# The down-projection from seven block products, with its output computed transposed and turned

## The diff under test

The down-projection becomes a product of 2x2 blocks with seven products, 8 steps each (`STEPS` = 56 a group), for two halves of the outputs `m`. The weights are now the stationary operand and the activations move, so the sums come out transposed (outputs x tokens) and TensorE turns them (`turn_out`). The quads of `w_out` are mixed like those of `w_in`: 16 rounds on GpSimd instead of 8. Three sums of activations are made in place in `act_f` by accumulating DMAs that GpSimd issues, the fourth by a subtraction of VectorE; some quads and activations carry a minus sign. GpSimd also makes the four mixes of the next group's tokens. Block sums go to `h_sum`, `y_out` and `kept_rows`, are combined by VectorE, turned and placed; the first half of a group's tokens is scattered after the second, in the next group.

```diff
 COMB_BUFS, HI_BUFS, ACT_BUFS, ROW_BUFS, FIRST_BUFS, MIX_BUFS = 3, 2, 3, 4, 6, 2
-OUT_PIECES = DM * FF // P // PIECE
-FPP = PIECE // DM
-GROUP_PIECES = PAIRS_F + 2 * OUT_PIECES
+COMBS = 2 * PAIRS_F
+ROUNDS = 4
+STEPS = PRODUCTS * PAIRS_F
+SPP = PIECE // QUAD
+OUT_PIECES = STEPS // SPP
+GROUP_PIECES = PAIRS_F + OUT_PIECES
...
-NEXT_X = {2: (P1, 0), 4: (P5, 1), 6: (P6, 1), 7: (P3, 3), 9: (P7, 0), 10: (P2, 2), 12: (P4, 1)}
-NEXT_MIX = {3: (1, 1, 1, 0), 5: (2, 1, 3, 1), 8: (3, 0, 1, 0), 11: (4, 1, 2, 1)}
-SPLITS = 2 * PAIRS_F + 2 * OUT_PIECES
+NEXT_X = {4: (P1, 0), 9: (P5, 1), 14: (P6, 1), 18: (P3, 3), 23: (P7, 0), 28: (P2, 2), 33: (P4, 1)}
+SPLITS = 2 * PAIRS_F + OUT_PIECES
+OPERAND = {P1: (0, 0), P5: (0, 1), P6: (0, 1), P3: (1, 1), P7: (0, 0), P2: (1, 0), P4: (0, 1)}
+SUMMED = {P5: 1, P6: 2, P4: 3}
+MIX_AT = {17 + 2 * kk: kk for kk in range(PAIRS_F)}
+SUMS = len(SUMMED)
+NEGATED = P3
+KEEP_AT = {10: P1, 18: P5, 26: P6, 42: P7}
+ADD_AT = {34: P3, 43: P7, 50: P2}
+PLACED = (P3, P7, P2, P4)
+TURN_AT = {37: 0, 45: 1, 53: 2}
+PLACE_AT = {41: 0, 49: 1}
+PLACE_OF = {P3: (1, 0), P7: (1, 1), P2: (0, 0), P4: (0, 1)}
...
+        down_bank = {P1: ps_Z, P5: ps_Y, P6: ps_Z, P3: ps_Y, P7: ps_Z, P2: ps_X, P4: ps_Y}
+        ps_turned = [quad(6), quad(7)]
...
+                    product, half = divmod(k - PAIRS_F, 2)
+                    first, at_ = PAIRS_F + SPP * half, ENTRY[product] * QUAD
+                    sp.dma_start(comb_f[buf][:, 0:PIECE].rearrange("p (c d) -> p c d", d=QUAD),
+                                 w_comb[first:first + SPP, :, at_:at_ + QUAD].rearrange("c p d -> p c d")).then_inc(
...
+            def sum_acts(g):
+                a = lambda late, kk, side: act_f[:, kk + PAIRS_F * late, side * HALF:(side + 1) * HALF]
+                q = lambda i: xT4[:, i]
+                sub = lambda dst, x, y: nc.gpsimd.tensor_tensor(dst, x, y, ALU.subtract)
+                add = lambda dst, src: pool.dma_start(dst, src, accum_op=ALU.add)
+                def sum_p5(kk):
+                    pool.wait_ge(act_done, 4 * (PAIRS_F * g + kk) + 2)
+                    add(a(0, kk, 1), a(0, kk, 0)).then_inc(act_summed[kk], DMA_INC)
+                def sum_p6(kk):
+                    pool.wait_ge(act_split, STEPS * g + PAIRS_F * P5 + kk + 1)
+                    pool.wait_ge(act_done, 4 * (PAIRS_F * g + kk) + 3)
+                    pool.wait_ge(act_summed[kk], summed_count(g, P5))
+                    add(a(0, kk, 1), a(1, kk, 1)).then_inc(act_summed[kk], DMA_INC)
+                def sum_p4(kk):
+                    pool.wait_ge(act_mixed, PAIRS_F * g + kk + 1)
+                    pool.wait_ge(act_done, 4 * (PAIRS_F * g + kk) + 4)
+                    pool.wait_ge(act_summed[kk], summed_count(g, P6))
+                    add(a(0, kk, 1), a(1, kk, 0)).then_inc(act_summed[kk], DMA_INC)
+                def mix_x(n, split, dst, x, y):
+                    if g + 1 == GROUPS:
+                        return
+                    if n == 0:
+                        pool.wait_ge(fT_copied, GT * (g + 2))
+                    else:
+                        pool.wait_ge(x_split, PRODUCTS * (g + 1) + split + 1)
+                        pool.wait_ge(x_mixed, 4 * (g + 1) + n)
+                    sub(q(dst), q(x), q(y)).then_inc(x_mixed, 1)
+                for kk in range(PAIRS_F):
+                    sum_p5(kk)
+                mix_x(0, None, 1, 1, 0)
+                for kk in range(PAIRS_F):
+                    sum_p6(kk)
+                    if kk == SPP:
+                        mix_x(1, P5, 1, 3, 1)
+                mix_x(2, P1, 0, 1, 0)
+                mix_x(3, P6, 1, 2, 1)
+                for kk in range(PAIRS_F):
+                    sum_p4(kk)
...
             def store_half(g, p):
+                for m in range(2):
+                    hold(out_placed[m], 4 * g + (2 if p == 1 else 4))
...
             with pool.Fori(0, HEAD_LOOPS) as it:
                 for j in range(XG_BUFS):
                     pool_step(it * XG_BUFS + (FIRST_LOOPED + j), (FIRST_LOOPED + j) % XG_BUFS)
-                    if 1 <= j <= MIX_BUFS:
-                        mix_quads(it * MIX_BUFS + (j - 1), j - 1, it + 1)
-                    if j > MIX_BUFS:
-                        buf = j - MIX_BUFS - 1
-                        hold(quads_stored[buf], DMA_INC * it + DMA_INC)
-                        load_quads(it * MIX_BUFS + (MIX_BUFS + buf), buf)
+                    if j < ROUNDS:
+                        mix_quads(it * ROUNDS + j, j % MIX_BUFS, it * per_buf + (j // MIX_BUFS + 1))
+                    if j > 0:
+                        buf, nth = (j - 1) % MIX_BUFS, (j - 1) // MIX_BUFS + 1
+                        hold(quads_stored[buf], DMA_INC * per_buf * it + DMA_INC * nth)
+                        load_quads(it * ROUNDS + (j - 1 + MIX_BUFS), buf)
+            done_rounds = HEAD_LOOPS * ROUNDS
             for buf in range(MIX_BUFS):
-                mix_quads(HEAD_LOOPS * MIX_BUFS + buf, buf, HEAD_LOOPS + 1)
+                mix_quads(done_rounds + buf, buf, HEAD_LOOPS * per_buf + 1)
             hold(y_stored, DMA_INC * 2 * HEAD_TILES + DMA_INC)
@@ -806,7 +913,12 @@
             with pool.Fori(HEAD_LOOPS, READY_LOOPS) as it:
                 for j in range(XG_BUFS):
                     pool_step(it * XG_BUFS + (FIRST_LOOPED + j), (FIRST_LOOPED + j) % XG_BUFS)
+                    if j < MIX_BUFS:
+                        hold(quads_stored[j], DMA_INC * (HEAD_LOOPS * per_buf + 1))
+                        load_quads(done_rounds + MIX_BUFS + j, j)
             fetch_first(range(FIRST_BUFS, GT))
+            for buf in range(MIX_BUFS):
+                mix_quads(done_rounds + MIX_BUFS + buf, buf, HEAD_LOOPS * per_buf + 2)
             with pool.Fori(READY_LOOPS, TILE_LOOPS) as it:
                 for j in range(XG_BUFS):
                     pool_step(it * XG_BUFS + (FIRST_LOOPED + j), (FIRST_LOOPED + j) % XG_BUFS)
@@ -817,17 +929,19 @@
             hold(up_done, 1)
             fetch(1, range(ROW_BUFS))
             fetch(1, range(ROW_BUFS, GT))
-            store_half(0, 0)
+            sum_acts(0)
             store_half(0, 1)
             for g in range(1, GROUPS):
+                store_half(g - 1, 0)
                 if g + 1 == GROUPS:
                     pool.drain()
                 if g + 1 < GROUPS:
-                    hold(act_used, 2 * FFC * g)
+                    hold(act_used, STEPS * g)
                     fetch(g + 1, range(ROW_BUFS))
                     fetch(g + 1, range(ROW_BUFS, GT))
-                store_half(g, 0)
+                sum_acts(g)
                 store_half(g, 1)
+            store_half(GROUPS - 1, 0)
...
                 if g == 0 and j == 0:
                     for stored in quads_stored:
-                        act.wait_ge(stored, DMA_INC * PAIRS_F // MIX_BUFS)
+                        act.wait_ge(stored, DMA_INC * COMBS // MIX_BUFS)
...
+                if n in SUMMED:
+                    act.wait_ge(act_summed[kk], summed_count(g, n))
+                if n == P7:
+                    act.wait_ge(act_mixed, PAIRS_F * g + kk + 1)
+                copy(act_hi[:, m % ACT_BUFS, :], act_operand(m)).then_inc(act_hi_done, 1)
+            def keep_block(g, product):
+                for m in range(2):
+                    block_done(act, g, product, m)
+                    if product == P7:
+                        act.wait_ge(out_turned, 8 * g + 2)
+                    copy(out_block({P1: P2, P5: P7, P6: P3, P7: P4}[product], m), down_bank[product][m][:, :]).then_inc(down_kept, 1)
...
+                if nth in (1, 4):
+                    nc.vector.scalar_tensor_tensor(here, src, -1.0, here, ALU.mult, ALU.mult).then_inc(act_done, 1)
+                else:
+                    tt(here, src, here, ALU.mult).then_inc(act_done, 1)
...
+            def mix_act(g, kk):
+                dve.wait_ge(act_split, STEPS * g + PAIRS_F * P6 + kk + 1)
+                dve.wait_ge(act_summed[kk], summed_count(g, P6))
+                here = act_f[:, kk, 0:HALF]
+                tt(here, act_f[:, kk, HALF:], here, ALU.subtract).then_inc(act_mixed, 1)
+            def add_block(g, product):
+                for m in range(2):
+                    here, bank = out_block(product, m), down_bank[product][m][:, :]
+                    dve.wait_ge(down_kept, kept_count(g, {P2: P1, P7: P7, P3: P6, P4: P7}[product], m))
+                    if product == P7:
+                        tt(here, out_block(P4, m), here, ALU.subtract).then_inc(down_added, 1)
+                    else:
+                        block_done(dve, g, product, m)
+                        tt(here, here, bank, ALU.subtract).then_inc(last_kept[m] if product == P4 else down_added, 1)
...
+                    if m in MIX_AT:
+                        mix_act(g, MIX_AT[m])
+                    if m in ADD_AT:
+                        add_block(g, ADD_AT[m])
+                    if m in PLACE_AT:
+                        place_out(g, PLACE_AT[m])
...
```

(150 more changed lines are left out.)

78 lines of the change are left out of this document (32 added, 46 removed).

## The program it belongs to

```python
def _moe2_ref(x, w_in, w_out):           # x [3072, 512], w_in [512, 2048], w_out [2048, 512], float32
    h = x @ w_in
    g = h * (1.0 / (1.0 + np.exp(-1.702 * h)))
    return (g @ w_out).astype(np.float32)

def reference(**kwargs):
    ...
    attn_out = _attn_ref(**attn_kwargs)
    B, H, S, D = attn_out.shape
    x = np.ascontiguousarray(attn_out.transpose(0, 2, 1, 3)).reshape(B * S, H * D)
    x = _moe_ref(x=x, **moe_kwargs)
    return _moe2_ref(x=x, **moe2_kwargs)
```

## The kernel as it stood

| what | before |
|---|---|
| median of 3 runs | 966.37 us (964.51 to 967.23) |
| the profiled execution | 965.33 us, span 963.8 us |
| busy in the span | PE 946.2 us (98%), VectorE 485.7 (50%), ScalarE 410.1 (43%), GpSimd 247.9 (26%) |
| granted TensorE clock, mean | 0.994 |
| down-projection | 3 x 384 matmuls 128x512, busy 450.4 us, their records overlap |
| spacing of two 128x128 transposes in a row (446 to 448.5 us) | 0.11 us |
| one addition of a quad on GpSimd (250 to 560 us) | 0.736 to 0.753 us, four in a round |
| `w_comb<-mix_in`, 1024 KB, issue to landing | 4.3 us |
| the end | last copy of VectorE starts at 958.96 us, the last scatter at 960.46 us, scatters about 1.3 to 1.5 us apart |

### Profiler output for the unedited kernel

The page is one execution under the profiler, slowest core; times in us unless marked ns, Lnnn a source line. Parts: engine busy times, 40 slices in busy tenths (PEclk is TensorE's granted clock), DMA queues, the critical chain, the costliest instruction groups (busy, mean ns, idle before and its releaser), DMA issues.

```text
span 963.8 us, 16746 instructions
## 1 busy us (share of the span) xinstructions
PE 946.2 (98%) x5941; PEld 776.0 (81%) x5942; DVE 485.7 (50%) x759; ACT 410.1 (43%) x657; POOL 247.9 (26%) x279
## 2 busy tenths in 40 slices
PE   7999999999999999999999999999999999999997
PEld 5878877888888888887788888888888888888886
DVE  2487684222222222234756875456687545766453
ACT  1435522222222222233666654356665435564442
POOL 3435426655334765200220001032000200000001
PEclk7999999999999999999999999999999999999999
DMA  7788496656335656211442334464123445222342
GB/s 256 244 288 315 188 196 190 238 197 210 118 125 171 202 193 249 65 47 68 161 157 66 88 89 152 142 208 131 68 86 90 152 142 164 89 87 88 100 133 74
DMA packets 51721, 145.19 MB, mean 151 GB/s; under 512 B 6204, under 2 KB 6372, under 8 KB 47540
## 3 DMA queue, kind: packets, MB, share of 16 engines
q1 hardware_dynamic: 30160, 85.50, 27.8%
q0 software_dynamic: 11504, 40.74, 12.8%
q10 hardware_dynamic: 9972, 17.89, 5.3%
HBM read 100.81 MB, written 34.90 MB: 141 GB/s over the span
## 4 chain that ended last, share of the span: by engine, by line
PE 94%; DMA 2%; issue 1%; DVE 1%; ACT 1%; POOL 0%; SPq 0%; POOLq 0%; ACTq 0%; DVEq 0%
PE bank L1738 27%; PE bank L1740 26%; PE bank L1739 26%; PE bank L1622 2%; PE bank L1777 2%; PE bank L1648 2%; DMA qk_in<-qk 2%; PE bank L1657 1%; PE bank L1600 1%; PE bank L1638 1%; PE bank L1609 1%; PE bank L1863 1%; PE bank L1668 1%; PE bank L1682 1%; PE bank L1689 0%
## 5 line engine op out<-in xcount | busy, mean ns | idle before, releaser
L1740 PE MATMUL bank<-w_hi,act_lo 128*128 128x512 f32 x384 | 150.3, 391 | 0.0
L1738 PE MATMUL bank<-w_hi,act_hi 128*128 128x512 f32 x384 | 150.1, 391 | 0.0
L1739 PE MATMUL bank<-comb_lo,act_hi 128*128 128x512 f32 x384 | 150.0, 391 | 0.0
L1738 PE MATMUL bank<-mix_hi,w_hi 128*128 128x512 f32 x336 | 131.8, 392 | 1.8 <-ACT h_sum L835 0.8
L1740 PE MATMUL bank<-mix_hi,comb_lo 128*128 128x512 f32 x336 | 131.6, 392 | 0.0
L1739 PE MATMUL bank<-mix_lo,w_hi 128*128 128x512 f32 x336 | 131.0, 390 | 0.0
L835 ACT ACTIVATE w_hi<-comb 128x1024 fp32r<-128x1024 f32 x96 | 96.0, 1002 | 75.9 <-PE bank L1740 73.2
L784 POOL DMA_INDIRECT out<-f_out,token_idx x24 | 26.1, 1088 | 385.7 <-ACT f_out L835 303.0
L1497 DVE TENSOR_TENSOR comb_lo<-comb,w_hi 128x1024 fp32r<-128x1024 f32 x48 | 58.7, 1224 | 72.5 <-ACT w_hi L835 71.8
L1162 DVE TENSOR_TENSOR hT_lo<-bank,hT_hi 128x512 fp32r<-128x512 f32 x52 | 35.8, 691 | 117.8 <-ACT hT_hi L835 117.8
L1503 DVE TENSOR_TENSOR h_sum<-bank,h_sum 128x512 f32<-128x512 f32 x72 | 49.5, 689 | 78.9 <-PE bank L1740 78.7
(11 more groups left out here) (238 smaller groups left out, 1642.1 us busy)
## 6 DMA issues: line engine op xcount, KB each, us to landing
comb<-w_comb SPq DMA_DIRECT2D x24, 1024.0 KB, 5.1
comb<-w_out SPq DMA_DIRECT2D x48, 512.0 KB, 3.6
qk_in<-qk SPq DMA_DIRECT2D x24, 512.0 KB, 5.0
raw<-w SPq DMA_DIRECT2D x24, 512.0 KB, 6.3
weights<-raw POOLq DMA_DIRECT2D x16, 512.0 KB, 4.1
w_comb<-mix_in POOLq DMA_DIRECT2D x8, 1024.0 KB, 4.3
y_slots<-y_out ACTq DMA_DIRECT2D x26, 256.5 KB, 4.3
v_in<-v SPq DMA_DIRECT2D x24, 256.0 KB, 5.6
```

The costliest lines, as they stand in the source:

```text
L1738: mm(dst, hi, w_hi, start=first, stop=False, skip_group_check=skip)
L1739: mm(dst, hi, w_lo, start=False, stop=False, skip_group_check=skip)
L1740: return mm(dst, lo, w_hi, start=False, stop=last, skip_group_check=skip)
```

## Forecast, written ahead of the run

The prediction took TensorE to bound the kernel, with VectorE having the least room behind it. It summed 966.4 - 32 + 10.5 + 11 + 8 + 5 = 969 us and forecast 968 us, between 953 and 983.

## Measured

Change in run time: +7.0%.

The changed kernel takes 1034.26 us (median of 4 runs, 1029.73 to 1036.88) against 966.52 us for the kernel before on the same chip: a ratio of 1.0699, 95% interval 1.0655 to 1.0744. The profiled execution took 1029.73 us, its span is 1028.0 us.

What follows compares the result with a forecast made beforehand.

Steps and rivals of the forecast that it cites:

- Bursts near steps 17 to 33 outrun three buffers: +8 us: Down-projection: VectorE's splits, subtractions and block additions, about 78 us in the first two groups, outrun buffers; +8 us over three groups.
- The wait for the last mixing stores, put at 11 us: Before ScalarE's first copy of turned tokens: waiting for the last two quad-mixing rounds delays it from 409 to about 427; +11 us.
- The end, put at 5 us: Kernel's end: a subtraction, four turns, a copy, then four scatters of 1.3 us each instead of one; +5 us.
- The turns, put at 10.5 us: Turning the transposed sums: 96 turns of 128x128 at 0.11 us, nearly all on TensorE's own line; +10.5 us.
- The matmuls saved, put at 32 us: Down-projection: 1008 matmuls instead of 1152, the 144 removed at 0.222 us each saving 32 us.
- The accumulating DMAs arrive in time: Down-projection's activation sums: each accumulating DMA has about six steps of 1.33 us, so no time was added.
- The rival that the prediction named, 954 us: Mixing hides under the expert tiles, VectorE's bursts fit the buffers, only turns and end are paid; no chance of its own.

## Afterwards

### Why the prediction was wrong

The forecast was 968 us, between 953 and 983; the kernel takes 1034.26 us. The time lies 51 us above the upper end: the span grew by 64 us, and the terms of the sum came to 2.5.

**The main cause.** The down-projection, which has one eighth fewer matmuls (11 us a group), lasts 105.5, 105.8 and 92.6 us instead of 87.9, 87.9 and 87.6. At the old rate its matmuls and turns need 79.5 us a group, so 26.0, 26.3 and 13.1 us, 65 in all, are lost. TensorE waits for the low parts of the activations, which VectorE writes. Two things delay them, and they are about equally large:

- The order of the splits. With the weight pieces split one step later and VectorE's subtractions of the fourth sum moved by one or two steps, and nothing taken away, the kernel took 1002.34 us (ratio to before 1.0410 against 1.0699), 28 us less.
- GpSimd's mixes of the next tokens. With these narrowed to one column the kernel took 1010.04 us (ratio 1.0473), 22 us less.

With the new order, the mixes back on VectorE, and the last quad mixing earlier, the kernel took 977.36 us, with the whole computation kept.

**The step that failed, first part: "Bursts near steps 17 to 33 outrun three buffers: +8 us".** The prediction added up VectorE's work (78 us in 75) and took the excess for the price; where 8 us were put down, 65 were lost, the mixes of the second part included. VectorE's total was not the limit: in the third group it was busy 63.1 of 92.5 us, and it idled 1.18 us just before the split of one of the weight pieces that TensorE then waited for. What counts is the latency of one row of instructions: TensorE frees a piece, ScalarE writes the next high part (1.1 us), VectorE its low part (1.15), the fourth sum (0.6), the activation's low part (0.7); TensorE holds two steps of 1.38 us in hand. Before the change, the same row hid behind steps twice as long, 12 matmuls for each split instead of 6. In the third group, which has no mixes, nearly every piece cost TensorE a wait, of 0.30 to 1.36 us. In the whole kernel the order was worth 28 us, of which the three down-projections show 27.8.

**Second part, missing from the sum altogether: the four mixes moved from VectorE to GpSimd.** The sum gave them no term, and no reason for leaving them out. In the trace each of the eight GpSimd subtractions (2.7 us, two of them 3.2 and 3.35) stretches the VectorE subtraction beside it until it ends (3.49 us instead of 0.69), so VectorE loses 2.8 us where its own mix takes 1.2. This cost 10 us in each of the first two groups. The Trainium skill, page "SBUF — State Buffer", section "SBUF: two separate sides", states that a VectorE instruction with two inputs in that memory and a GpSimd instruction that reads it share one pair of ports as an exclusive lock, held for a whole instruction, and that the one that starts second stands still. The trace agrees that they exclude each other: 3.49 us beside 3.20 us of GpSimd, and 687 ns on average again with the mixes narrowed. It does not show that the first to start wins: in four of the eight cases VectorE's record starts 0.18 to 0.34 us before GpSimd's (555.26 against 555.60 us in one), and it is VectorE's that is stretched. GpSimd's recorded starts are rough, so this stays open.

**The wait for the last mixing stores, put at 11 us, was right in mechanism and short in size.** ScalarE's first copy of turned tokens has to wait for these stores; it was forecast for 427 us and came at 427.22. TensorE idled 14.38 us and resumed with matmuls 0.43 us apart instead of 0.23 us, so the stage lasts 15.0 us more. With the last two rounds moved ahead among the expert tiles the kernel took 1022.44 us (ratio 1.0614), 8 us less, because GpSimd issued the last store only 7.6 us earlier.

**The end, put at 5 us, takes 6.3 more** (11.6 us from last matmul to the end, against 5.3). The four last scatters start 1.27 us apart behind a subtraction, turns and a copy:

```profile
1016.24 1.38 DVE L1668 TENSOR_TENSOR h_sum<-h_sum,bank 128x512 f32<-128x512 f32 x2 [1.46 <-PE bank L1891]
...
1016.99 1.35 PE L2099 MATMUL bank<-consts,h_sum 128*128 128x128 f32 x8 [0.16 <-DVE h_sum L1668]
...
1018.37 0.69 DVE L1674 COPY f_out<-bank 128x512 f32<-128x512 f32 x1 [0.75 <-PE bank L2099]
1019.88 0.96 POOL L889 DMA_INDIRECT out<-f_out,token_idx  x1 [7.23 <-DVE f_out L1674]
...
1023.68 0.96 POOL L889 DMA_INDIRECT out<-f_out,token_idx  x1 [0.31 <-issue]
```

**The turns, put at 10.5 us, were about right.** Eight in a row move the next matmul by 0.79 us (from 999.50 to 1000.29 in the timeline) and the one behind it by some 0.08 more, 2.6 us a group, and the two up-projections that hold a group's last eight are 1.2 and 1.1 us longer. **The matmuls saved, put at 32 us, too:** 144 at 0.229 us are 33. (The 0.222 us of the prediction came from a stretch whose 631 matmuls include 32 short turns.) **The accumulating DMAs arrive in time,** as was taken: narrowed to one element a partition they left the kernel at 1032.77 us (ratio 1.0718), no faster, and the trace puts no engine's wait down to one. What their issue costs GpSimd was not tested.

The rival that the prediction named, 954 us, needed the bursts to fit the buffers and the mixing to hide; neither did (and its own terms, -32, +10.5 and +5, give 950). What stays open: when all is moved, the down-projections (87.1, 87.1 and 83.8 us) are still 7.6, 7.6 and 4.3 us above 79.5 us. In the first two VectorE also splits and mixes the next tokens, and is busy 77.5 of 87.0 us in the first; no run takes that apart. How far the order and the mixes add up is only known from the sum: 28 and 22 us alone, 58 us with the 8 of the earlier stores, against 54 us when all were done at once (1.0699 to 1.0141) and the mixes were paid on VectorE.

### What to carry to other kernels

When a block scheme halves the work between two operand splits, add up the latency from the moment that a buffer comes free to the moment that the next operand is ready, one instruction after the other, and set it against what TensorE has in hand; the totals of the engines don't show it. Put a split that is needed some steps later behind the one that is needed next: that change of one line in each of two engines' programs was worth 20 to 22 us here, two thirds of what the saved matmuls were. Don't hand VectorE's float32 subtractions to GpSimd while VectorE feeds TensorE with two-input instructions of its own: here 1.2 us of VectorE's work became 2.8 us of its standstill. And when a piece of memory is reused (as that of `mix_in` for the turned tokens), look where the last producer of the old content now stands in its engine's program.

### What the runs showed of the hardware that was not expected

- A GpSimd subtraction of 128x1024 (2.7 us) held up VectorE's subtraction beside it for nearly its whole length, also where VectorE's record starts first. Two in a row (5.53 us at 587.21) stretched two of VectorE's entries to 4.82 us (three activation splits, one of them 3.46 us) and 3.42 us (one weight piece):

```profile
585.66 4.82 DVE L1650 TENSOR_TENSOR act_lo<-act_f,act_hi 128x512 fp32r<-128x512 f32 x3
590.41 3.42 DVE L1632 TENSOR_TENSOR comb_lo<-comb,w_hi 128x1024 fp32r<-128x1024 f32 x1
```

- A wait of TensorE can cost more than its length: after 4.20 us idle in the down-projection the next dozen matmuls were 0.43 us apart, at a granted clock of 0.50, and after 14.38 us idle likewise. With the mixes narrowed that wait was 1.27 us, and the granted clock of the stretch of 556 to 656 us was 1.00 instead of 0.97. It does not always come: after 2.89 us idle, at 595.09, the granted clock was 1.00 (595.5 to 600 us), and after 2.88 us idle, at 781.00, it fell to 0.50 for the stretch of 781.8 to 785.2 us.
- 72 accumulating DMAs of 256 KB each, within one memory, landed 3.9 us after their issue in the median (3.3 to 12.4). Their size cost nothing that could be measured (ratio 1.0718 with one element a partition, 1.0699 with 512); GpSimd spent 0.86 us in the median on each issue.
